# Keys and queries in separate blocks, and the last group's inverse assembled by VectorE

## The edit

In memory and in `kq` the order of a group is now block (keys, queries), unit, token in place of unit, block, token. Each load brings one block, as two DMAs of 16 units; four semaphores for a buffer stand in place of two. The "g" pieces wait for the keys and the "a" pieces for the queries. The load of beta is issued between the first keys and the first queries. For the last group, the corners and the copies of `w` and `x` are left out of ScalarE's stream and stand at the end of VectorE's.

```diff
-    kq[p] = sb(f"kq{p}", [P, U, 2, C])
+    kq[p] = sb(f"kq{p}", [P, 2, U, C])
...
-            def load_kq(g, c):
-                us = slice(HU * c, HU * c + HU)
-                sp.dma_start(kq[g % 4][:, us],
-                             kq_g[g].rearrange("h d (u s t) -> (h d) u s t", s=2, t=C)[:, us]).then_inc(
-                                 kq_in[g % 4][c], 16)
+            def load_kq(g, s):
+
+                for c in range(2):
+                    us = slice(HU * c, HU * c + HU)
+                    sp.dma_start(kq[g % 4][:, s, us],
+                                 kq_g[g].rearrange("h d (s u t) -> (h d) s u t", s=2, t=C)[:, s, us]).then_inc(
+                                     kq_in[g % 4][s][c], 16)
...
             load_kq(0, 0)
+            sp.dma_start(beta[:].rearrange("p g t -> p (g t)"), beta_g).then_inc(beta_in, 16)
             load_kq(0, 1)
-            sp.dma_start(beta[:].rearrange("p g t -> p (g t)"), beta_g).then_inc(beta_in, 16)
...
-                if 0 < i < G and n == 0:
+                if 0 < i < G - 1 and n == 0:
                     solved_x(i, 0)
                     corners(i, 1)
...
-                if i and n == 1:
+                if 0 < i < G - 1 and n == 1:
                     solved_w(i, 1)
-                if i and n == 2:
+                if 0 < i < G - 1 and n == 2:
                     solved_x(i, 1)
...
-                if n == N - 1 and i + 1 < G:
+                if n == N - 1 and i + 1 < G - 1:
                     solved_w(i + 1, 0)
                     corners(i + 1, 0)
...
-                    pe.wait_ge(kq_in[g % 4][p // 2], 16 * (g // 4) + 16)
+                    pe.wait_ge(kq_in[g % 4][0 if what == "g" else 1][p // 2], 16 * (g // 4) + 16)
...
+            def last_inverse(g):
+
+                dve.wait_ge(tcols_ok, g + 1)
+                dve.wait_ge(u_done, N * (g - 1))
+                for a in range(4):
+                    part = dve.tensor_copy(tt[g % 2][quarter(a), :, H * (a % 2):H * (a % 2) + H], t_cols[quarter(a)])
+                    if a % 2:
+                        part.then_inc(corner_ok, 1)
+                for c in range(2):
+                    us = slice(HU * c, HU * c + HU)
+                    m = turn["w", g, c]
+                    dve.wait_ge(ga_done, m + 1)
+                    dve.wait_ge(ga_out, m)
+                    dve.tensor_copy(w_sb[:, us], coupling(m, slice(0, P))).then_inc(ga_out, 1)
+                    m = turn["x", g, c]
+                    dve.wait_ge(ga_done, m + 1)
+                    for a in (0, 2):
+                        part = dve.tensor_scalar(tt[g % 2][quarter(a), us, H:C], coupling(m, quarter(a)), -1.0, None,
+                                                 ALU.mult)
+                    part.then_inc(ga_out, 1)
+
+            last_inverse(G - 1)
...
-    kq = np.stack([by_columns(inputs["k"]), queries], axis=6)
+    kq = np.stack([by_columns(inputs["k"]), queries], axis=3)
```

More of the change, by code:

```diff
@@ L91, in attention @@
         w_sb = sb("w_sb", [P, U, H])
-        kq[1] = sb("kq1", [P, U, 2, C])
+        kq[1] = sb("kq1", [P, 2, U, C])
         group_buffers(1)
@@ L105, in attention @@
         y_sb = sb("y_sb", [P, NB, PR, 2, D])
-        kq[0] = sb("kq0", [P, U, 2, C])
+        kq[0] = sb("kq0", [P, 2, U, C])
         group_buffers(0)
@@ L115, in attention @@
         ps_ga = [bank("ps_ga0"), bank("ps_ga1")]
-        kq_in = [[sem(f"kq{p}_in{c}") for c in range(2)] for p in range(4)]
+        kq_in = [[[sem(f"kq{p}_in{s}{c}") for c in range(2)] for s in range(2)] for p in range(4)]
         k_ld = [sem("k_ld0"), sem("k_ld1")]
@@ L395, in piece @@
                 if p % 2 == 0:
-                    pe.wait_ge(kq_in[g % 4][p // 2], 16 * (g // 4) + 16)
+                    pe.wait_ge(kq_in[g % 4][0 if what == "g" else 1][p // 2], 16 * (g // 4) + 16)
                 for j in range(QU):
                     for lo in HEADS:
-                        x = kq[g % 4][lo:lo + C, QU * p + j]
+                        x = kq[g % 4][lo:lo + C, :, QU * p + j]
                         last = pe.matmul(ps_ga[m % 2][lo:lo + C, C * j:C * j + C], x[:, 0],
@@ L450, in tensor @@
                             rows = slice(lo, lo + C)
-                            last = pe.matmul(ps_r[lo:lo + C, D * j:D * j + D], kq[i % 4][rows, PR * n + j, 0],
+                            last = pe.matmul(ps_r[lo:lo + C, D * j:D * j + D], kq[i % 4][rows, 0, PR * n + j],
                                              s_sb[rows, b, j], start=False, stop=True, skip_group_check=True)
@@ L485, in tensor @@
                             if j0 >= NB:
-                                pe.matmul(ps_y[out, at:at + D], kq[g % 4][lo:lo + C, PR * m + j, 1],
+                                pe.matmul(ps_y[out, at:at + D], kq[g % 4][lo:lo + C, 1, PR * m + j],
                                           s_sb[lo:lo + C, b, j], start=True, stop=False)
```

## The program it belongs to

```python
# q, k, v: (4, 8, 768, 48); beta: (4, 8, 768)
k_n = k / (np.linalg.norm(k, axis=-1, keepdims=True) + 1e-06)
state = np.zeros((B, H, D, D))
for t in range(S):
    y[:, :, t] = q_t @ state
    v_old = k_n_t @ state
    state = state + beta_t * outer(k_n_t, v_t - v_old)
# then x = y, tokens by 384 channels
x = x + real(fft(fft(x, axis=1), axis=2)); x = x + relu(norm(x) @ w_ch1) @ w_ch2
u, v = split(relu(x @ w_in)); out = (u * (w_spatial @ norm(v) + b)) @ w_out
```

## Where the time went without the edit

| What | Value |
|---|---|
| median of 3 runs | 956.68 us |
| the profiled execution's own time | 955.61 us |
| its span | 953.5 us |
| TensorE (PE) busy | 856.9 us, 90% |
| VectorE (DVE) busy | 464.5 us, 49% |
| ScalarE (ACT) busy | 310.3 us, 33% |
| GpSimd (POOL) busy | 201.1 us, 21% |
| mean granted TensorE clock | 0.912 |

### Profiler output for the unedited kernel

The page is one execution under the profiler, slowest core; times in us unless marked ns, Lnnn a source line. Parts: engine busy times, 40 slices in busy tenths (PEclk is TensorE's granted clock), DMA queues, the critical chain, the costliest instruction groups (busy, mean ns, idle before and its releaser), DMA issues. The chain is left out here.

```text
span 953.5 us, 24628 instructions
## 1 busy us (share of the span) xinstructions
PE 856.9 (90%) x10634; PEld 818.4 (86%) x10634; DVE 464.5 (49%) x1081; ACT 310.3 (33%) x665; POOL 201.1 (21%) x167
## 2 busy tenths in 40 slices
PE   6378888989877699999999999999689999999998
PEld 6378887889865589999999999999579989999897
DVE  4999976979163825333443243321472242342421
ACT  4246465674630302211122111111361241331421
POOL 3123213033001720800350000000032132232231
PEclk9757789797875889999999999999799999999999
DMA  9400514314335030022000101000532010000001
GB/s 376 128 34 29 188 58 159 106 40 151 121 103 170 1 112 7 17 67 66 8 17 17 57 17 50 27 10 17 173 106 67 33 41 33 25 0 25 26 1 50
DMA packets 31162, 65.13 MB, mean 68 GB/s; under 512 B 3482, under 2 KB 25315, under 8 KB 29539
## 3 DMA queue, kind: packets, MB, share of 16 engines
q1 hardware_dynamic: 31074, 63.85, 19.7%
HBM read 47.06 MB, written 14.16 MB: 64 GB/s over the span
## 5 line engine op out<-in xcount | busy, mean ns | idle before, releaser
L1039 PE MATMUL m_ps_h<-m_unt_hi,m_w_hi 128*128 128x256 f32 x432 | 122.7, 284 | 5.2 <-DVE m_h_lo L1220 3.2
L1039 PE MATMUL m_ps_h<-m_unt_hi,m_w_lo 128*128 128x256 f32 x432 | 121.9, 282 | 0.0
L1039 PE MATMUL m_ps_h<-m_unt_lo,m_w_hi 128*128 128x256 f32 x432 | 121.9, 282 | 0.0
L948 ACT ACTIVATE m_h_hi<-m_ps_h 128x512 fp32r<-128x512 f32 x72 | 43.1, 598 | 182.5 <-PE m_ps_h L1039 182.4
L1220 DVE SCALAR_TENSOR_TENSOR m_h_lo<-m_ps_h,m_h_hi 128x512 fp32r<-128x512 f32 x72 | 49.7, 691 | 99.5 <-ACT m_h_hi L948 99.3
L1039 PE MATMUL m_ps_d<-m_w_hi,m_h_hi 128*128 128x384 f32 x288 | 97.5, 338 | 0.0
L1039 PE MATMUL m_ps_d<-m_w_lo,m_h_hi 128*128 128x384 f32 x288 | 96.4, 335 | 0.0
L1039 PE MATMUL m_ps_d<-m_w_hi,m_h_lo 128*128 128x384 f32 x288 | 96.3, 334 | 0.0
L1039 PEld LDWEIGHTS m_ps_h<-m_unt_hi,m_w_hi 128*128 128x128 f32 x432 | 81.8, 189 | 6.0 <-DVE m_h_lo L1220 3.6
L1039 PEld LDWEIGHTS m_ps_h<-m_unt_hi,m_w_lo 128*128 128x128 f32 x432 | 82.9, 192 | 0.0
L1039 PEld LDWEIGHTS m_ps_h<-m_unt_lo,m_w_hi 128*128 128x128 f32 x432 | 82.2, 190 | 0.0
(11 more groups left out here) (205 smaller groups left out, 1960.5 us busy)
## 6 DMA issues: line engine op xcount, KB each, us to landing
kq<-kq_g SPq DMA_DIRECT2D x12, 1024.0 KB, 7.9
v_in<-v_g SPq DMA_DIRECT2D x6, 768.0 KB, 9.8
k_in<-k_g SPq DMA_DIRECT2D x6, 768.0 KB, 11.1
x_scr<-y_sb SPq DMA_DIRECT2D x24, 192.0 KB, 1.8
stage<-w_ch SPq DMA_DIRECT2D x6, 768.0 KB, 9.2
x_scr<-m_x_sb SPq DMA_DIRECT2D x24, 192.0 KB, 1.9
g_x<-x_scr SPq DMA_DIRECT2D x24, 192.0 KB, 3.5
out<-g_y SPq DMA_DIRECT2D x24, 192.0 KB, 1.9
```

Of the source, the lines that this page charges most:

```text
L948: act.activation(h_hi[:, 2 * g:2 * g + 2], ps_h[g % 2][:, :].rearrange("p (f t) -> p f t", f=2), ACT.Relu).then_inc(h_hi_ok, 1)
L1039: last = pe.matmul(out, first[x], second[y], start=(k == 0 and m == 0), stop=(k == n - 1 and m == 2))
```

## Measured

New time over old: 0.9949, so faster.

The changed kernel takes 952.27 us (median of 20 runs, 945.84 to 955.79) against 956.69 us for the kernel before (20 runs, 954.28 to 960.72). The ratio is 0.9949, 95% interval 0.9934 to 0.9964: 0.5% faster, 4.9 us by the ratio, between 3.4 and 6.3 us. The profiled execution took 951.4 us, its span is 949.2 us, against 955.61 and 953.5 before.

The account below looks back on a forecast made before the run. The prediction took the first load's wait, VectorE's nearly always busy chain and TensorE's corner wait at the last group as bounds: 956.7 - 1.2 (start) - 2.5 (hand-over) = 953.0 us, range 949.8 to 956.4.

Parts of the forecast that it names:

- The first wait shrinks by the time of half a megabyte: At the start, TensorE's first wait is for 0.5 MB, not 1 MB; at 422 GB/s the first landing gains 1.2 us.
- The start reaches the end one for one: The 1.2 us start gain reaches the end, since VectorE's chain, busy 37.08 of 40 us, releases the attention steps.
- The 2.52 us that TensorE stood for the second corner copies go: At the hand-over from group 4 to 5, TensorE's ps_u wait until 251.34 disappears; counted as 2.5 us.
- The steps after them shift whole, as do the mixer's first loads.: After the hand-over's wait goes, later steps and the mixer's first loads move earlier by the whole gain.
- VectorE may start the mixer's folding 1 us late: At the mixer, against the shifted tokens; VectorE's idle stretch before its next tokens absorbs this 1 us.
- Between the two places: Between start and hand-over: later loads nearly keep volume and order, no wait for them stands in the rows; no gain counted.
- The feared loss by the clock: TensorE's clock, granted 0.67 from 60 to 100 us, drops a tenth, twice over: 7 us lost, ending at 960; slower 0.07.

## Afterwards

### Why the prediction was right, and where a step of it missed

I forecast 953.0 us with 949.8 to 956.4; it came out at 952.27 us, 0.5% faster than 956.69. The forecast was a sum of two gains: 1.2 us at the start, where TensorE's first matmul now waits for 0.5 MB of keys and not for 1 MB of keys and queries, and 2.5 us at the hand-over to the last group, where TensorE had waited for ScalarE's copies of two corners of the inverse. The main cause of the outcome is these two together: each was put in alone. With the separate key and query blocks alone the time was 0.9971 of the kernel before (0.9953 to 0.999), with only the last group's corner copies moved to VectorE 0.9975 (0.9958 to 0.9992). Together that makes 0.9946; the whole change measured 0.9949. With the whole last inverse alone on VectorE, which is what the change does, it was 0.9986 (0.9969 to 1.0003), and the product is 0.9957, also inside the interval of the whole change (0.9934 to 0.9964). So the first gain is shown by its own time, the second by one of two runs and by the traces.

In what follows, the lead at a step is how many us earlier than in the kernel before ScalarE copies that step's product in one trace (48 steps, 0 to 47), and the corners are the four copies of finished 32x32 blocks into the last group's inverse.

- The first wait shrinks by the time of half a megabyte. Right: I took 1.2 us from the DMA's 422 GB/s, and the first matmul came 1.47 us earlier (4.52 for 5.99 us), VectorE's first instruction on the data 1.32 us earlier.
- The start reaches the end one for one. Right as far as it can be measured: with the first matmul held back to 8.83 us the whole gain was gone, 956.84 us against 957.18 for the kernel before. VectorE's first transpose was 3.74 us later than in the changed kernel by this, and the time was 5.4 us longer (3 to 8, estimated from the two intervals). In seven traces the lead at step 8 was that of VectorE's first transpose within 0.2 us.
- The 2.52 us that TensorE stood for the second corner copies go. The mechanism is right: the wait is gone, and with the corners alone on VectorE steps 38 to 40 took 7.94 us in place of 10.10, 2.16 us less. In the changed kernel these two steps took 8.38 us, 1.72 us less, since TensorE also stood 0.90 us at a coupling, where the profile names no semaphore. The term of 2.5 us was some 0.3 to 0.8 us too large.
- "The steps after them shift whole, as do the mixer's first loads." This step failed. Of the 6.02 us of lead that the changed kernel had at step 40, 4.50 were left at step 42 and 3.78 at the mixer, and the five steps from 38 to 43 took 25.09 us against 25.32 before. TensorE stood 2.71 us at one ps_r (the product of state and keys). The mixer's first 2.3 MB of weight loads come earlier with the steps and kept the DMA engines 94% busy from 252 to 258 us; when they were issued three steps later this gap shrank to 0.24 us, and one of 4.18 us opened at a later ps_u (the product with the inverse) under the moved loads. What the earlier steps trigger collides with them. The packet times kept in the traces show with what. On the queue that brings instructions a packet of 16,384 bytes ran from 254.67 to 255.56 us, inside the gap of 2.71 us, 6.15 us after the one before it (the three intervals ahead of that one were 3.8 to 4.5 us), and TensorE went on 1.34 us after its end. The gap of 4.18 us ended 1.47 us after such a packet (267.82 to 268.75), the gap of 0.90 us at the coupling 1.34 us after one. So TensorE waited for its own next instructions there, as far as these times can tell; the records do not say for which engine a packet was. The Trainium skill, "Runtime: NRT & Kernel Launch", section "Instruction fetch mechanics", says that an engine's sequencer fetches its instructions in blocks of 16 KiB through a DMA queue of its own, and that the cost of crossing a block is "mostly hidden". The trace agrees with the block (69 packets with 1.13 MB on the instruction queue, 16.4 KB each), and not with the hiding while other loads fill the DMA engines: there the measurement decides.
- The clock at the hand-over had no term in the forecast, and it moved the time there by as much as the gaps did. In the kernel before the same loads brought no gap: from 256 to 264 us the DMA engines were 89% busy, and TensorE was busy for all of the 8 us, at a granted clock of 0.50, its lower level of 1.2 GHz. From step 38 to 43 the granted clock was 0.73 before and 0.86 in the changed kernel: TensorE was busy 2.74 us less there and idle 2.51 us more. That the slower pace is why no fetch came late before is argued from these figures and was not tried.
- VectorE may start the mixer's folding 1 us late, and this is absorbed. It starts 2.49 us earlier than before while the steps around it are 4.50 us ahead, so it is 2 us late and not 1; the idle time ahead of its next tokens takes that up, and these come 3.77 us earlier than before.
- Between the two places nothing was forecast. The changed kernel's one trace gained 2.8 us more from step 8 to step 38. With the last inverse alone, and the start as before, steps 8 to 38 took the same time as before within 0.04 us, and the four other kernels with the new blocks gained 0.7 to 2.0 us there. With the corners alone it gained 0.4 us. Whether the order of the later loads does a part of that, or only where the clock's half-speed stretches fall, is open: single traces wander by this much, and the timed runs cannot tell 1 us. As an estimate, the means over the traces are 1.6 us at the start (VectorE's first transpose in the three kernels with the new blocks and an early start), 1.7 us from step 8 to 38 (the five kernels with new blocks) and 1.4 us from step 38 to the mixer (the six with the corners on VectorE, from -0.5 to 3.7 us), 4.7 us together beside 4.4 us between the medians. The first and the last make 3.0 us where 3.7 were forecast. So the forecast came near in part by luck: a gain that it did not have stood in for what was given back at the hand-over.

The feared loss by the clock did not come: it was granted at 0.63 from 20 to 60 us, against 0.69 before, but at 0.77 from 60 to 100 us, against 0.67, and at 0.917 over the whole profiled execution, against 0.912.

### What to carry to other kernels

A load that the first instruction waits for should bring what that instruction reads and nothing else, in the layout too; if the chain behind it is serial, the gain reaches the end: with the start held back the whole gain was lost here. Copies that depend on finished data alone belong on an engine that is idle there, and not between the copies of a recurrence. Before the waits taken away are added up, look at which transfers the earlier steps set off, and what shares the DMA engines with them.

### What the runs showed of the hardware that I had not expected

TensorE's gaps without a semaphore stand at the same few instructions in the last hand-over (a coupling, a ps_y, a ps_u, a ps_r), and their length changes. With the mixer's weight loads issued later they were 0.34, 0.17, 0.59 and 0.24 us, in the changed kernel 0.90, 0.72, 0.86 and 2.71 us. Only the last of these falls under the weight loads, which are issued from 250.46 us on; why the first three are longer than in the other run was not tried. The kernel before has none of the four, and the one with the new blocks alone only the first. The first three in TensorE's timeline of the changed kernel (the fourth is the 2.71 us ahead of 256.90):

```profile
242.88 0.82 PE L427 MATMUL ps_ga<-t_cols,w_sb 32*32 32x32 f32 x40 [0.90 <-issue]
...
247.01 0.26 PE L493 MATMUL ps_y<-u_sb,score 64*64 64x48 f32 x2 [0.72 <-issue]
...
250.98 0.38 PE L471 MATMUL ps_u<-r_sb,tt 64*64 64x48 f32 x6 [0.86 <-issue]
```

From 235 to 265 us the traces hold 28 gaps without a semaphore of 0.15 us or more, in seven of the eight, and each ended 1.2 to 1.6 us after the end of a 16,384-byte packet on the instruction queue. Other such packets were followed by no gap. This common distance is what points to a late fetch.

The matmuls at the start do not run at one pace. In the changed kernel the copies of the Gram pieces come 1.70, 1.71 and 1.00 us apart (6.54, 8.24, 9.95, 10.95), in the kernel before 1.71, 1.63 and 0.93 (8.00, 9.71, 11.34, 12.27). The matmuls follow each other every 53 ns at first and every 29 ns later; the switch comes at 10.0 us in the changed kernel and at 11.1 us in the kernel before, 1.1 us apart where the first matmuls are 1.47 us apart, so that 1.47 us at the first matmul became 1.32 at the last piece. The profile's granted clock reads 1.00 in both windows from 6 to 13 us and does not show this; but 53 ns is also the pace of such matmuls in the kernel before at 230 us, where it reads 0.50 (28 of them in 1.76 us), and 29 ns that at 234 us, where it reads 1.00 (28 in 1.00 us). With the first matmul waiting for all keys the switch came at 10.1 us, which left VectorE 0.58 us of lead although TensorE began only 0.19 us before the kernel before; with the weight loads later it came at 8.2 us, and the lead was 2.02 us. What sets that moment was not tried.
